# Recurrent attention and two MLPs on one core: an item's outputs moved directly in front of the next item's scores products

**Profile.** How to read it: one execution, slowest core, us unless ns; L and a number is a source line. 1 busy time by engine, 2 the same in 40 slices (tenths; PEclk the granted TensorE clock), 3 DMA queues, 4 the chain that set the end, 5 groups by cost and what they waited for, 6 DMA issues and landing times.

```text
span 1099.8 us, 21617 instructions
## 1 busy us (share of the span) xinstructions
PE 979.2 (89%) x9056; PEld 820.1 (75%) x9056; DVE 560.8 (51%) x1342; ACT 339.8 (31%) x648; POOL 283.3 (26%) x338
## 2 busy tenths in 40 slices
PE   1346778999898999999999979999999999999997
PEld 1336777878787777777778868888888888888886
DVE  5987666666756656665764212243433333333332
ACT  1231223222222323322232335533333333333332
POOL 5654333334534344443330035300000000000000
PEclk9976889999989999999999999999999999999999
DMA  4521122222221223212120043300101010010000
GB/s 118 185 80 37 38 59 52 49 69 52 59 66 43 66 48 78 68 37 66 41 63 15 30 129 99 117 1 1 58 1 58 1 58 1 1 58 1 29 1 29
DMA packets 97296, 56.67 MB, mean 52 GB/s; under 512 B 51248, under 2 KB 89520, under 8 KB 97200
## 3 DMA queue, kind: packets, MB, share of 16 engines
q1 hardware_dynamic: 97200, 55.30, 18.4%
HBM read 41.11 MB, written 14.16 MB: 50 GB/s over the span
## 4 chain that ended last, share of the span: by engine, by line
PE 71%; DVE 22%; issue 4%; DMA 1%; SPq 1%; ACT 1%; ACTq 0%; DVEq 0%
PE pO L609 27%; PE pH L592 24%; PE pX L592 9%; DVE scores L838 8%; DVE f L732 4%; PE pX L504 3%; PE pZ L557 2%; DVE state L808 2%; PE pZ L487 2%; DVE sf L732 1%; PE pZ L545 1%; DVE scores L815 1%; PE pX L512 1%; DVE t L732 1%; DVE g_lo L854 1%
## 5 line engine op out<-in xcount | busy, mean ns | idle before, releaser
L609 PE MATMUL pO<-g_hi,w_hi 128*128 128x512 f32 (+2 forms) x624 | 240.4, 385 | 12.3 <-DVE g_lo L854 11.9
L609 PE MATMUL pO<-g_hi,w_lo 128*128 128x512 f32 (+2 forms) x624 | 233.3, 374 | 0.0
L609 PE MATMUL pO<-g_lo,w_hi 128*128 128x512 f32 (+2 forms) x624 | 233.2, 374 | 0.0
L854 DVE TENSOR_TENSOR g_lo<-g,g_hi 128x512 fp32r<-128x512 f32 (+2 forms) x208 | 142.3, 684 | 159.1 <-ACT g_hi L697 159.1
L592 PE MATMUL pH<-x_hi,w_hi 128*128 128x512 f32 (+2 forms) x480 | 187.5, 391 | 10.5 <-ACT g L693 5.6
L592 PE MATMUL pH<-x_lo,w_hi 128*128 128x512 f32 (+2 forms) x480 | 182.2, 380 | 0.0
L592 PE MATMUL pH<-x_hi,w_lo 128*128 128x512 f32 (+2 forms) x480 | 181.7, 378 | 0.0
L396 POOL TENSOR_TENSOR r<-r,alpha 112x128 f32<-112x128 f32 (+2 forms) x120 | 90.2, 768 | 254.8 <-DMA r<-q_t 251.0
L609 PEld LDWEIGHTS pO<-g_hi,w_hi 128*128 128x128 f32 x624 | 117.7, 189 | 42.8 <-DVE g_lo L854 18.1
L697 ACT ACTIVATE g_hi<-g 128x512 fp32r<-128x512 f32 (+2 forms) x208 | 124.7, 599 | 78.0 <-DVE g L913 74.5
L693 ACT ACTIVATE g<-pH 128x512 f32<-128x512 f32 (+2 forms) x112 | 59.8, 534 | 254.0 <-PE pH L592 254.0
(11 more groups left out here) (62 smaller groups left out, 1218.8 us busy)
## 6 DMA issues: line engine op xcount, KB each, us to landing
alpha<-a_t SPq DMA_DIRECT2D x48, 96.0 KB, 2.3
r<-q_t SPq DMA_DIRECT2D x192, 24.0 KB, 1.8
k<-k_t SPq DMA_DIRECT2D x48, 96.0 KB, 2.3
v<-v_l SPq DMA_DIRECT2D x96, 48.0 KB, 2.4
attn_out<-y SPq DMA_DIRECT2D x48, 96.0 KB, 2.3
x_raw<-hidden SPq DMA_DIRECT2D x6, 768.0 KB, 5.8
out_t<-o SPq DMA_DIRECT2D x6, 768.0 KB, 4.3
w_raw<-w_in SPq DMA_DIRECT2D x8, 384.0 KB, 5.3
```

The lines of the kernel that those rows point to most:

```text
L609: last = nc.tensor.matmul(pO[m][:, 0:w], wout(wp, f, m), gp[N % 2][:, 0:w], start=(f == 0 and n == 0), stop=(f == NF - 1 and n == 2))
L854: nc.vector.tensor_tensor(GL[N % 2][:, 0:w], g_raw(N), GH[N % 2][:, 0:w].bitcast(F32), ALU.subtract).then_inc(gl_done, 1)
```

**Timings so far.**

- time, median of 3 runs: 1094.33 us (1093.78 to 1101.58)
- profiled execution: time, span: 1101.56 us, 1099.8 us
- PE, PEld busy: 979.2 us (89%), 820.1 us (75%)
- DVE, ACT, POOL busy: 560.8 us (51%), 339.8 us (31%), 283.3 us (26%)
- 50 to 200 us: PE busy, granted clock: 105.27 us of 150, 0.85
- 200 to 300 us: 90.03 us of 100, 0.95
- 300 to 400 us: 90.68 us of 100, 0.95
- 400 to 500 us: 95.78 us of 100, 1.00
- 500 to 600 us: 95.68 us of 100, 1.00
- 600 to 1099 us: 488.36 us of 499, 1.00

**Computes.**

```python
for t in range(S):
    state = alpha[:, :, t, :, None] * state + np.einsum('bhd,bhe->bhde', k[:, :, t], v[:, :, t])
    y[:, :, t] = np.einsum('bhd,bhde->bhe', q[:, :, t], state)
x = y.transpose(0, 2, 1, 3).reshape(B * S, H * D)
h = x @ w_in1;  x = (h * (1.0 / (1.0 + np.exp(-1.702 * h)))) @ w_out1
h = x @ w_in2;  out = (h - np.tanh(h)) @ w_out2
```

**Modification.** An item's outputs no longer stand at the end of its second (odd) period, after `down`. They stand in the next even period, after its `up` and directly in front of the next item's scores products. ScalarE's two copies move accordingly: they come after the gelu of the even period and in front of its copy to the high part g_hi, where they had come near the end of the odd period. VectorE's list of "late" weight parts is keyed by the same table and so moves from the odd periods to the even ones.

```diff
@@ gaps()
             scores_at[T * NF + 2 * n] = j
-            outputs_at[T * NF + 2 * n + 1] = j
+            outputs_at[T * NF + 2 * n + 2] = j
             j += 1
@@ TensorE
             for N in range(ALLB * NF):
                 up(*divmod(N, NF))
+                if N in OUTPUTS_AT:
+                    item_outputs(OUTPUTS_AT[N])
                 if N in SCORES_AT:
                     item_scores(SCORES_AT[N])
                 if N:
                     down(*divmod(N - 1, NF))
-                if N in OUTPUTS_AT:
-                    item_outputs(OUTPUTS_AT[N])
             down(ALLB - 1, NF - 1)
@@ ScalarE
                     nc.scalar.activation(SG[N % 2][:], pH(N), ACT.Tanh).then_inc(sg_done, 1)
+                if N in OUTPUTS_AT:
+                    copy_outputs(OUTPUTS_AT[N])
                 act.wait_ge(g_done, N + 1)
                 nc.scalar.activation(GH[N % 2][:, 0:w], g_raw(N), ACT.Copy).then_inc(gh_done, 1)
@@
                     x_high(T + 1)
-                if N in OUTPUTS_AT:
-                    copy_outputs(OUTPUTS_AT[N])
                 if T == L1B - 1:
```

**After the run.** The kernel now needs 4.2% less time.

| | before | after |
|---|---|---|
| time, median | 1096.56 us (1093.78 to 1101.58, 4 runs) | 1051.74 us (1047.99 to 1052.76, 4 runs) |
| profiled execution: time, span | 1101.56 us, 1099.8 us | 1047.99 us, 1046.2 us |

The ratio is 0.958, 95% interval 0.9534 to 0.9626: 44.8 us less, about twice the 21 us forecast. The two profiled executions lie 53.6 us apart, since that of before is the slowest of its runs and that of after the fastest. What follows splits the 53.6 us of the traces; the difference of the medians is that of the result.

What follows compares the result with a forecast made beforehand. The prediction took TensorE, between about 100 and 570 us, to be held partly by waits for VectorE's scores, not always by its own matmuls. Its sum was 1094.3 - 25 + 6 - 2 = 1073 us, range 1061 to 1087.

Steps and rivals of the forecast that it cites:

- What bounds the kernel there: Between about 100 and 570 us, TensorE stands still before the outputs' key transposes for VectorE's scores, 39.7 us in 29 waits.
- 25 us of the wait removed: Of 39.7 us before the outputs, 25 go: nearly all in blocks of 384 and 512 tokens, some left in 256.
- The wait for g_lo stays: TensorE's second wait, 11.1 us in total, stays, since VectorE's path from the scores products to g_lo is the same.
- The added copies, 6 us: ScalarE's two copies, no longer hidden by `up`, add 0.15 us for each of 43 items, 6 us.
- the fewer entries, part of 2 us: One entry into the small products fewer per item gives back, together with the clock, perhaps 2 us.
- The clock, the rest of 2 us: Less time at the lower granted clock, 0.85 and 0.95 in the early stretches, gives back, with fewer entries, perhaps 2 us.
- The forecast's way to a slower kernel: Both copies stall each visit and delayed g_hi delays g_lo: 39 us added, 1108 us; slower by over 1% had chance 0.08.

**Why the gain was twice the forecast.**

The main cause of the 44.8 us is that TensorE no longer waits for VectorE's scores before an item's outputs: this wait fell from 39.7 us to 4.4, since four blocks of nine matmuls instead of three now stand between an item's scores products and its outputs. With 22.3 us of this wait put back by extra VectorE work in the new kernel, the time rose by 24.0 us, from 1051.7 to 1075.7; the wait for g_lo fell by 5.1 us there, and the clock fell as well. With the one visit to an item's small products moved in front of `up`, which keeps the four blocks but changes place and neighbours, the kernel took 1051.4 us.

The step of the forecast that failed is what it put beside the waits: 6 us more for ScalarE's copies, 2 us less for clock and entries, together 4 us more. In the traces TensorE's busy time fell by 22.8 us instead, through the clock and the merged visit. For the waits it had 25 us; TensorE's idle time fell by 28.3 us.

- **What bounds the kernel there: right.** The forecast took the wait before the outputs as what the change removes, and it was.
- **25 us of the wait removed: right for the wide blocks, too little for the block of 256 tokens.** In the blocks of 384 and 512 tokens the wait fell by 22.2 us, from 24.8 to 2.6. The forecast left the wait of the block of 256 mostly standing, because `up` is shorter there, but it fell from 14.1 to 1.8 us, of which 5.1 us came back as a wait for g_lo. The longest wait, 6.75 us, was taken for one of the opening items and unchanged. It stood in the block of 256, right behind a VectorE operation of 4.31 us, and the new kernel has no wait before the outputs over 1.8 us.
- **The wait for g_lo stays: wrong in size.** It grew from 11.1 to 15.9 us; why it grew was not tested by itself. With g_lo done two masked copies earlier on VectorE the wait for it fell to 2.3 us, the one before the outputs rose from 4.4 to 21.8 us, and the kernel took 1052.8 us. Only with three products moved as well, from the longer to the shorter item of each pair on VectorE, did it take 1041.7 us.
- **The added copies, 6 us, and the fewer entries, part of 2 us: the wrong sign together.** The copies are nearly covered by the scores products in front of pX, as forecast; TensorE's loads wait 0.2 us at most for the keys. But a visit costs more than the forecast gave it. In blocks of 512 tokens, where nothing waits, a second visit per item, made by a third of `down` between outputs and scores products, with the copies hidden again, costs 2.93 us in 16 items, 0.18 us each, or 7.9 us for 43 items. Over the whole kernel (that of 1041.7 us) the second visit cost 16.3 us, all the rest of it in the blocks of 256 and 384 tokens, as busy time. The forecast had merging the visits, with the copies uncovered, cost about 5 us. About 0.10 us of a visit is a longer step into the small products and 0.14 us slower first matmuls behind them, less some 0.05 us for the copies. The Trainium skill, "TensorEngine Tiling (Array Packing)", says under "Key Properties" that changing the tiling mode drains TensorE; the traces agree in so far as each change of shape shows such a step, but no run here separates a drain from other causes.
- **The clock, the rest of 2 us: far too small.** The granted clock was 0.82 in the block of 256 tokens and 0.94 in those of 384, and is 0.93 and 1.00 now: less time at 1.2 GHz instead of 2.4. TensorE's busy time fell with it. With the old waits filled by 198 redundant matmuls, and still two visits for each item, the old kernel ran at 1.00 in the 384 blocks, its own work there took an estimated 9.5 us less of TensorE, and its time was the same (1096.3 us) although 31 us of work were added and only 23 us of wait taken. The forecast had read the clock beside the waits and given it almost nothing. The Trainium skill, "TensorE: Matmul & The Clock Gate", in its section on HAM oscillation, warns of idle gaps on TensorE as what brings the clock down. The traces agree in kind: in the old kernel matmuls 0.32 us apart instead of 0.17 begin 1.7 us behind a wait of 1.72 us, and with the waits filled or removed the clock of these blocks is 1.00. In the block of 256 tokens the waits are not the whole account: with a second visit and 3.1 us less idle time its clock was 0.87 instead of 0.93.

Summed over the 38 items up to the end of the 512 blocks, in the two traces: 28.3 us less idle (34.5 before the outputs, 38.9 to 4.4; g_lo took back 6.4, 11.1 to 17.5, a first wait ahead of the 95 us mark included), and 22.8 us less busy for the same matmuls. Of the latter 13.1 us are in the 384 blocks, 9.5 of them the clock and 3.6 left for the merged visit; 4.1 us are in the 512 blocks, where the clock was 1.00 before and after, and fit the merged visit too. Both together are 7.7 us for 32 items, 0.24 us each. The 5.5 us of the 256 block are clock and visit together, and no run divides them. The traces differ by 53.6 us and the medians by 44.8, so each term is somewhat smaller in a typical run. By the medians the terms can't be told apart more closely than that.

The forecast's way to a slower kernel, each visit stalled by both copies and g_lo late behind g_hi, did not happen. With the copies behind g_hi the time was the same, 1050.9 us; with the visit in front of `up`, where VectorE stands still 46.8 us for g_hi, it was 1051.4 us.

**What to carry to other kernels.**

When two engines hand an item back and forth, count the other work that stands between handing over and needing the result, around the whole cycle: merging both of TensorE's visits moved one more block of matmuls into that gap, and saved a visit as well. When a wait on TensorE is to be removed, look at the granted clock behind it and add what it gives back (here 9.5 us in the two 384 blocks, beside 11.4 us of idle time). Once the gap is long enough, balance what the slower engine does between items (here 10 us more, 1041.7 us); the same edits in the old order gave nothing (1096.8 us).

**What was not expected of the hardware.**

- 31 us of redundant matmuls on TensorE cost nothing (ratio 1.0001, 0.9985 to 1.0018): they took up 22.9 us of waits, and the granted clock rose from 0.82 to 0.96 and from 0.94 to 1.00 in the blocks of 256 and 384 tokens.
- One of VectorE's smallest operations was its longest among the items of the kernel before. It works on 8 elements a partition, takes 0.16 us elsewhere, and TensorE's longest wait before the outputs (6.75 us, until 108.32) stands behind it. GpSimd was in a chain of operations at that time. First VectorE, then the end of TensorE's wait, then GpSimd, in the kernel before (start us, duration us):

```profile
103.60 4.31 DVE L732 TENSOR_TENSOR t<-f 112x8 f32<-112x8 f32 x1
```

```profile
108.32 0.68 PE L487 MATMUL pZ<-ident,k 48*64 48x48 f32 x16 [6.75 <-DVE scores L838]
```

```profile
103.97 1.06 POOL L456 TENSOR_TENSOR q<-r,f 112x512 f32<-112x512 f32 x1
104.99 3.85 POOL L400 TENSOR_TENSOR w_lo<-w_raw,w_hi 128x384 fp32r<-128x384 f32 x4
```

The Trainium skill, "GPSIMD Engine Reference", section "Specifications", says that GpSimd shares its SBUF interfaces with VectorE and contends with VectorE instructions that have two SBUF inputs, as this one has. The overlap fits that; no run here took the GpSimd work away, so it isn't shown. In the new kernel a VectorE operation of 128x384 took 4.90 us in the same block, and the wait for g_lo behind it was 2.5 us. Such operations may be why the block of 256 tokens differs by some us between kernels that differ little (76.7 and 79.1 us).
